# A delta-rule attention stage: loads and stores issued singly behind levels of the inversion, weights in parts, key norms one chunk a step

## The diff under test

The sums for the norms are taken one chunk a step and six chunks ahead, and the small operations after them are spread over the next places of the same step, without the operation that follows each wait. The loads of a step are issued one by one, each once a level of the preparation is done; the ten stores of a step's output are issued in three groups in the step after; the weights `w_in` and `w_sg` are cut into nine parts, and these and the three small tensors are issued one a step, the last in step 11. Two buffers of one chunk replace one of three chunks.

```diff
-        k_all = sb("k_all", [P, NB, 2 * SD])
-        ssq = sb("ssq", [P, 2 * NB, SL])
+        k_all = sb("k_all", [P, 2, 2 * SD])
+        ssq = sb("ssq", [P, 2, 2 * NB, SL])
...
+        weight_parts = [(to[:, c, :], src[:, c, :]) for to, src in weights[:2] for c in range(to.shape[1])] + weights[2:]
...
-            def load_k_all(nb):
-                if nb:
-                    sp.wait_ge(summed, nb)
-                sp.dma_start(k_all[:], k_tok[:, NB * nb:NB * nb + NB, :]).then_inc(k_all_in, 16)
+            def load_k_all(c):
+                if c >= 2:
+                    sp.wait_ge(summed, c - 1)
+                sp.dma_start(k_all[:, c % 2, :], k_tok[:, c, :]).then_inc(k_all_in[c % 2], 16)
...
-            def store_y(i):
-                for t in HALVES:
-                    sp.wait_ge(y_read[t], i + 1)
+            def store_y(i, some):
+                if some.start is None:
+                    for t in HALVES:
+                        sp.wait_ge(y_read[t], i + 1)
                 y = y_sb[:].rearrange("p t (l a) c -> p (t l) a c", l=n.B // 2)
                 x = xT[:].rearrange("p k (b s) -> p k b s", b=n.B)
-                for rows, p, to, k in pieces:
+                for rows, p, to, k in pieces[some]:
                     sp.dma_start(x[to, k, :, 1 + i * C:1 + i * C + C], y[rows, :, p, :]).then_inc(y_stored, 16)
+
+            def after_join(q, lv):
+                sp.wait_ge(join_ready[1], NL * q + lv + 1)
 
             load_k_dim(0)
             load_k_all(0)
             sp.dma_start(coef[:], dram["beta"].rearrange("p (i h) -> p i h", h=SL)).then_inc(beta_in, 16)
+            load_k_all(1)
             for to, name in ((upper, "upper"), (id32, "id32"), (id16, "id16"), (minus_id16, "minus_id16"),
                              (pair_mask, "pair_mask"), (level_mask, "level_mask")):
                 sp.dma_start(to[:], dram[name]).then_inc(consts_in, 16)
+            load_k_all(2)
             load_k_dim(1)
             load_v_row(0)
-            load_k_all(1)
+            load_k_dim(2)
+            load_k_all(3)
+            load_k_all(4)
             sp.wait_ge(q_zeroed, 2)
             load_q_dim(0)
             load_k_row(0)
-            load_k_dim(2)
             load_v_row(1)
-            load_q_dim(1)
-            load_k_row(1)
-            for to, src in weights:
-                sp.dma_start(to, src).then_inc(keep["weights_in"], 16)
+            load_k_all(5)
+            load_k_all(6)
+            third = len(pieces) // 3
+
             for i in range(NS):
-                if i % NB == 1 and i // NB + 2 < NS // NB:
-                    load_k_all(i // NB + 2)
+                ahead = i + 1 < NS
+                if i:
+                    store_y(i - 1, slice(None, third))
+                if 0 < i and ahead:
+                    for e in LANES:
+                        sp.wait_ge(rhs_ready[e], i)
+                    load_v_row(i + 1)
+                if ahead:
+                    after_join(i + 1, 1)
+                    load_q_dim(i + 1)
+                if i:
+                    store_y(i - 1, slice(third, 2 * third))
+                if ahead:
+                    after_join(i + 1, 2)
+                    load_k_row(i + 1)
+                if i:
+                    store_y(i - 1, slice(2 * third, None))
 
                 for e in LANES:
                     sp.wait_ge(scores_done[e], i + 1)
                 if i + KB < NS:
                     load_k_dim(i + KB)
-                if i + 2 < NS:
-                    load_q_dim(i + 2)
-                    load_k_row(i + 2)
-                    for e in LANES:
-                        sp.wait_ge(rhs_ready[e], i + 1)
-                    load_v_row(i + 2)
-                store_y(i)
+                if ahead:
+                    after_join(i + 1, 4)
+                    if i + AHEAD + 1 < NS:
+                        load_k_all(i + AHEAD + 1)
+                for to, src in weight_parts[i:i + 1]:
+                    sp.dma_start(to, src).then_inc(keep["weights_in"], 16)
+            for to, src in weight_parts[NS:]:
+                sp.dma_start(to, src).then_inc(keep["weights_in"], 16)
+            store_y(NS - 1, slice(None, None))
             sp.wait_ge(y_stored, NST * NS)
 
         @block.gpsimd
@@ -297,38 +324,55 @@
             nc.vector.memset(xT[:].rearrange("p k (b s) -> p k b s", b=n.B)[:, :, :, 0:1], 0.0)
             dve.wait_ge(beta_in, 16)
 
-            def norms(nb):
+            def total(c):
+                dve.wait_ge(squared, c + 1)
+                nc.vector.tensor_reduce(ssq[:, c // NB % 2, 2 * (c % NB):2 * (c % NB) + 2, :],
+                                        k_all[:, c % 2, :].rearrange("p (l h d) -> p l h d", l=2, d=n.D), op=ALU.add,
+                                        axis=AX).then_inc(summed, 1)
+
+            def lengths(nb):
+
                 some = slice(2 * NB * nb, 2 * NB * (nb + 1))
 
-                def done(ins, k):
-                    ins.then_inc(coef_step, 1)
+                def after(k):
                     dve.wait_ge(coef_step, nb * 10 + k)
-                    nc.vector.memset(wait_here[:], 0.0)
-
-                def total():
-                    dve.wait_ge(squared, nb + 1)
-                    nc.vector.tensor_reduce(ssq[:], k_all[:].rearrange("p i (l h d) -> p (i l) h d", l=2, d=n.D), op=ALU.add,
-                                            axis=AX).then_inc(summed, 1)
-
-                def newton():
+
+                def first_part():
                     dve.wait_ge(rooted, nb + 1)
-                    done(nc.vector.tensor_tensor(tmp[:], root[:], root[:], ALU.mult), 1)
-                    done(nc.vector.tensor_tensor(tmp[:], tmp[:], ssq[:], ALU.subtract), 2)
-                    done(nc.vector.tensor_scalar(length[:], root[:], 2.0, 2e-6, ALU.mult, ALU.add), 3)
-                    done(nc.vector.reciprocal(inverse[:], length[:]), 4)
-
-                def finish():
-                    done(nc.vector.tensor_tensor(tmp[:], tmp[:], inverse[:], ALU.mult), 5)
-                    done(nc.vector.scalar_tensor_tensor(length[:], root[:], 1e-6, tmp[:], ALU.add, ALU.subtract), 6)
+                    nc.vector.tensor_tensor(tmp[:], root[:], root[:], ALU.mult).then_inc(coef_step, 1)
+                    nc.vector.tensor_scalar(length[:], root[:], 2.0, 2e-6, ALU.mult, ALU.add).then_inc(coef_step, 1)
+
+                def second_part():
+                    after(2)
+                    nc.vector.tensor_tensor(tmp[:], tmp[:], ssq[:, nb % 2], ALU.subtract).then_inc(coef_step, 1)
+                    nc.vector.reciprocal(inverse[:], length[:]).then_inc(coef_step, 1)
+
+                def third_part():
+                    after(4)
+                    nc.vector.tensor_tensor(tmp[:], tmp[:], inverse[:], ALU.mult).then_inc(coef_step, 1)
+
+                def fourth_part():
+                    after(5)
+                    nc.vector.scalar_tensor_tensor(length[:], root[:], 1e-6, tmp[:], ALU.add, ALU.subtract).then_inc(coef_step, 1)
+
+                def fifth_part():
+                    after(6)
                     nc.vector.tensor_copy(norm[:, some, :], length[:])
-                    done(nc.vector.reciprocal(inverse[:], length[:]), 7)
-
-                def coefficients():
-                    done(nc.vector.tensor_tensor(tmp[:], inverse[:], inverse[:], ALU.mult), 8)
-                    done(nc.vector.tensor_tensor(coef[:, some, :], tmp[:], coef[:, some, :], ALU.mult), 9)
-                    done(nc.vector.tensor_scalar(coef_neg[:, some, :], coef[:, some, :], -1.0, None, ALU.mult), 10)
-
-                return total, newton, finish, coefficients
+                    nc.vector.reciprocal(inverse[:], length[:]).then_inc(coef_step, 1)
+
+                def sixth_part():
+                    after(7)
+                    nc.vector.tensor_tensor(tmp[:], inverse[:], inverse[:], ALU.mult).then_inc(coef_step, 1)
+
+                def seventh_part():
+                    after(8)
+                    nc.vector.tensor_tensor(coef[:, some, :], tmp[:], coef[:, some, :], ALU.mult).then_inc(coef_step, 1)
+
+                def eighth_part():
+                    after(9)
+                    nc.vector.tensor_scalar(coef_neg[:, some, :], coef[:, some, :], -1.0, None, ALU.mult).then_inc(coef_step, 1)
...
             def step(i, advance=True, prepare=True):
                 q = i + 1
-                parts = norms(i // NB + 1) if advance and i % NB == 0 and i + NB < NS else ()
+                parts = lengths(i // NB + 1) if advance and i % NB == 0 and i + NB < NS else []
+
+                def part():
+                    if parts:
+                        parts.pop(0)()
+
                 if prepare:
                     each(join, q, 0)
+                part()
                 if advance:
                     each(residual, i)
+                part()
                 if prepare:
                     each(join, q, 1)
+                part()
                 if advance:
```

(51 more changed lines are left out.)

## The program it belongs to

```python
# attention: B, H, S, D = 4, 8, 768, 48
k_n = k / (np.linalg.norm(k, axis=-1, keepdims=True) + 1e-06)
for t in range(S):
    kt, vt, bt = (k_n[:, :, t], v[:, :, t], beta[:, :, t, None])
    y[:, :, t] = np.einsum('bhd,bhde->bhe', q[:, :, t], state)
    v_old = np.einsum('bhde,bhd->bhe', state, kt)
    state = state + bt[:, :, :, None] * np.einsum('bhd,bhe->bhde', kt, vt - v_old)
x = y.transpose(0, 2, 1, 3).reshape(B, S, H * D)
# token mixing: h = gelu(x @ w_in), one half normalised, times w_sg over tokens, gate, @ w_out, + x
# channel mixing: shift by one token, relu(xk @ w_k) ** 2 @ w_v, times sigmoid(xr @ w_r)
```

## The kernel as it stood

| quantity | value |
|---|---|
| time, median of 3 (lowest to highest) | 906.35 us (904.51 to 907.48) |
| profiled execution: time, span | 906.39 us, 904.6 us |
| busy share of the span: PE, DVE, ACT, POOL | 85%, 58%, 40%, 26% |
| granted TensorE clock, whole span | 0.93 of full speed |
| stretch 150 to 180 us: PE busy, DVE busy, matmuls, PEclk | 21.63 us, 21.81 us, 645, 0.77 |
| stretch 180 to 210 us: the same | 26.17 us, 21.75 us, 904, 0.89 |
| ScalarE at the end of the stage: three `w_in` copies | from 352.92 us, 2.93 us |
| the first instructions of the next stage that use the output | 370.94 us |

### Its profile

The page is one execution under the profiler, slowest core; times in us unless marked ns, Lnnn a source line. Parts: engine busy times, 40 slices in busy tenths (PEclk is TensorE's granted clock), DMA queues, the critical chain, the costliest instruction groups (busy, mean ns, idle before and its releaser), DMA issues. The chain is left out here.

```text
span 904.6 us, 25863 instructions
## 1 busy us (share of the span) xinstructions
PE 770.8 (85%) x11048; PEld 702.9 (78%) x11048; DVE 527.4 (58%) x910; ACT 359.2 (40%) x642; POOL 235.9 (26%) x209
## 2 busy tenths in 40 slices
PE   1686877787679787499999999999489999999998
PEld 0575767676568776388888888888489999999998
DVE  5587767876768765653363353443684565456642
ACT  6552546344545455441241331321144343344332
POOL 4755645366436650320020010110420000000000
PEclk9997899788888899799999999999679999999999
DMA  8722443234423231240000000000000000000000
GB/s 229 250 79 72 96 97 90 72 86 96 96 77 68 52 79 21 57 161 1 1 0 0 0 0 0 0 1 1 0 1 27 1 26 26 26 13 13 26 26 26
DMA packets 36763, 45.09 MB, mean 50 GB/s; under 512 B 22720, under 2 KB 28096, under 8 KB 36672
## 3 DMA queue, kind: packets, MB, share of 16 engines
q1 hardware_dynamic: 36672, 43.73, 17.5%
HBM read 34.28 MB, written 4.72 MB: 43 GB/s over the span
## 5 line engine op out<-in xcount | busy, mean ns | idle before, releaser
L354 DVE TENSOR_TENSOR joined<-bank,level_mask 128x512 f16<-128x512 f32 x144 | 93.1, 689 | 38.7 <-PE bank L552 38.5
L246 POOL TENSOR_TENSOR ib<-neg_b,id 64x512 f16<-64x512 f32 x48 | 61.5, 1281 | 110.6 <-DVE neg_b L338 107.7
L460 ACT ACTIVATE inv<-bank 128x512 f16<-128x512 f32 x96 | 53.0, 597 | 84.1 <-PE bank L566 84.1
L464 ACT ACTIVATE inv_t<-bank 128x512 f16<-128x512 f32 x120 | 65.6, 608 | 30.5 <-PE bank L570 30.5
L720 PE MATMUL bank<-xk_hi,w_k_hi 128*128 128x384 f32 x192 | 65.8, 343 | 12.4 <-DVE xk_lo L1352 12.4
L961 POOL TENSOR_TENSOR rstd<-vareps,neg_half 128x1 f32<-128x1 f32 x24 | 23.7, 987 | 195.4 <-DVE vareps L983 195.4
L1304 DVE TENSOR_TENSOR sq<-kr 128x384 f32<-128x384 f32 x64 | 38.5, 603 | 54.0 <-ACT kr L1216 53.9
L1216 ACT ACTIVATE kr<-bank 128x384 f32<-128x384 f32 x64 | 31.2, 490 | 96.7 <-PE bank L722 96.7
L720 PE MATMUL bank<-w_in_hi,x_tile_hi 128*128 128x512 f32 x144 | 57.9, 402 | 13.7 <-DVE x_tile_lo L971 13.7
L720 PE MATMUL bank<-k_hi,w_v_hi 128*128 128x384 f32 x192 | 64.9, 338 | 4.1 <-DVE k_lo L1309 4.1
L722 PE MATMUL bank<-xk_hi,w_k_lo 128*128 128x384 f32 x192 | 65.3, 340 | 0.0
(11 more groups left out here) (150 smaller groups left out, 2007.2 us busy)
## 6 DMA issues: line engine op xcount, KB each, us to landing
k_row<-in_k_row SPq DMA_DIRECT2D x12, 512.0 KB, 6.2
k_dim<-in_k_dim SPq DMA_DIRECT2D x24, 192.0 KB, 3.8
k_all<-in_k_tok SPq DMA_DIRECT2D x4, 1152.0 KB, 5.6
v_row<-in_v_row SPq DMA_DIRECT2D x12, 384.0 KB, 6.4
q_dim<-in_q_dim SPq DMA_DIRECT2D x24, 192.0 KB, 5.1
out_dram<-o_sb SPq DMA_DIRECT2D x8, 576.0 KB, 2.9
xT<-y_sb SPq DMA_DIRECT2D x72, 48.0 KB, 2.2
raw<-in_w_sg SPq DMA_DIRECT2D x1, 2304.0 KB, 20.0
```

Of the source, the lines that this page charges most:

```text
L246: nc.gpsimd.tensor_tensor(ib16[q % 2][half(t), e, :, half(t)], neg_b[half(t), e], id32[half(t), half(t)].unsqueeze(1).to_broadcast([C, SL, ...
L354: nc.vector.tensor_tensor(blocks(joined[lv][:, e], lv, 0), packed(bank_a[e], lv), mask, ALU.mult).then_inc(join_ready[e], 1)
L460: nc.scalar.activation(blocks(inv[:, e], lv, 0), packed(bank_a[e], lv), ACT.Copy).then_inc(inv_ready[e], 1)
L464: nc.scalar.activation(blocks(inv_t[q % 2][:, e], lv, 1), packed(bank_b[e], lv), ACT.Copy).then_inc(invt_ready[e], 1)
```

## Forecast, written ahead of the run

In the attention stage no engine is full; a step is a chain of waits between TensorE, VectorE and ScalarE. Norms 12 + loads 4 - prologue 1.5 - end 3 = 11.5 us gained, giving 895 us, between 882 and 906.

## Timing with the edit

The kernel now needs 2.5% less time.

The changed kernel takes 882.46 us (median of 4 runs, 880.95 to 883.93) against 905.43 us (903.77 to 907.48) before: ratio 0.975, 95% interval 0.972 to 0.978, about 23 us less. The forecast was 895 us, 11.5 us less. The profiled execution has a span of 880.2 us where it had 904.6.

The account below looks back on a forecast made before the run.

Parts of the forecast that it names:

- A norm step is 7.7 us longer than a plain one, 23 us in all.: Attention stage, before the change: plain step about 25.8 us, norm step 33.5 us; norms cost three times 7.7 us, 23 us.
- 3 us a norm step and 2 us over the plain steps remain of the norm work.: VectorE in the attention steps: 9 us and 2 us of the norms' 23 us remain after the change, 12 us gained.
- Spreading the loads gives 4 us.: TensorE's "issue" waits before products of keys with the state, 13.5 us in six steps: spread loads give back 4 us.
- The prologue is 1.5 us later.: Prologue of the attention stage: the two early sums delay it by about 1.5 us.
- The end is 3 us later, because ScalarE waits for the last small weight.: Stage end: ScalarE's w_in copies wait for the last small weight, the last output copy stands behind them: about 3 us later.
- The other side: Every step: late spread loads and stores or held-up TensorE instructions cost 1.5 us in each of 12 steps, 912 us; slower 0.10.

## Afterwards

### Why the direction was right and the size half of what it was

The main cause of the 23 us is the block of small operations on VectorE: eleven operations on 48 columns with their waits, 5.5 us long, which stood ahead of the work that the next step waits for, in three steps. With only this block put back into the changed kernel it took 902.6 us instead of 882.5, a ratio to the kernel before of 0.995 instead of 0.975: 18 us. The second cause is the loads. With the norms changed and the loads of a step still issued in one bundle the ratio was 0.986; spreading loads, stores and weights as well made it 0.975, 10 us more. The parts overlap and do not add up: the change of the norms gave 13 us without the spread loads and 20 us beside them, the spread loads 2 us without the change of the norms and 10 us beside it.

Against the forecast of 11.5 us, 8 us were missed in the norm work that was thought to remain and 6 us in the loads. Both errors go the same way, so the direction was no luck of terms that cancel, though 882.5 us lies only just inside the range of 882 to 906.

Point by point, as the prediction had it:

1. "A norm step is 7.7 us longer than a plain one, 23 us in all." Right, a little high. In the kernel before, the three intervals between scores that hold norms are 33.0 us each and the other seven 26.1 us in the mean: 6.9 us a step, 21 us in all. In the changed kernel the same three are 25.2 us and the others 25.9 us, so all of it is gone.

2. "3 us a norm step and 2 us over the plain steps remain of the norm work." This is the term that failed. It took 11 us off the gain. With all norm work behind chunk 2 left out, the changed kernel took 880.4 us, a ratio of 0.971 instead of 0.975: 0.4%, about 3 us, is all that the work cost, and the two intervals touch. VectorE is busy about three quarters of a step and waits for TensorE behind most levels. An operation of 0.2 to 1.15 us put among them goes into the waits. The forecast counted a part of the durations as if they still stood on the path, although it had said that VectorE often waits there.

3. "Spreading the loads gives 4 us." Mechanism right, size too small: beside the changed norms it gave 10 us. TensorE stops in the middle of a group of matmuls while a step's bundle of loads keeps the DMA engines 93% to 99% busy. In the kernel with the norms changed and the bundle kept, leaving the bundle out (the first chunks are used again) brought the pauses at the two products behind it, scores with updates and keys with the state, from 26.5 to 8.4 us and the kernel from 895.8 to 872.8 us. The prediction knew the pauses at one product only (13.5 us) and left out what a pause does to the clock: behind a pause of 4.04 us the granted clock went from 1.00 to 0.50, which is 1.2 GHz instead of 2.4. Over the steps the clock rose from 0.86 to 0.91, and TensorE's busy time for the same matmuls fell from 219.3 to 212.9 us.
4. "The prologue is 1.5 us later." It was 0.2 us later. The two early sums took 1.81 us together, in a part of the prologue where VectorE waited 2.0 and 2.5 us for GpSimd, and the first scores came at 59.6 us instead of 59.4.

5. "The end is 3 us later, because ScalarE waits for the last small weight." It was 2 us: from the last scores to the next stage 14.1 us against 12.2, and 12.1 with the weights issued earlier. The last step itself was 1.7 us longer too, but not for this wait: it was 19.5 us with the weights early and 19.7 without, against 18.0 before the change. Issuing the weights earlier, two parts a step, did not make the kernel faster (886.0 us); the first six intervals were 5 us longer in its profile.

6. The other side, loads that come late or hold up TensorE's instructions by 1.5 us in every step, 912 us (its own terms make 913: 18 us on top of 895): did not come. The changed kernel moves more in the steps (107 GB/s against 85) and pauses less at the two products (12.9 us against 20.9). In slices of 1 us its DMA engines are at 85% or more for 29 us and for at most 2 us on end, where it was 59 us and up to 6 us on end.

What stays open is why the spread loads gave 10 us beside the changed norms and 2 us without them. The pauses at the two products go the same way: spreading took them from 26.5 to 12.9 us beside the changed norms, and from 20.9 to 17.1 us without. So a good part of the difference lies in the kernel with the norms alone, whose pauses were longer than before any change. Its bundle also holds a chunk of keys in the first steps, and its profile is that of its slowest execution; neither was tried apart. The spread loads also bring the 2 us at the end with them, whether the norms are changed or not.

### What to carry to other kernels

Where no engine is full, price a chain of small operations by what stands behind it: here one block ahead of awaited work cost its whole length in every such step (5.8 us for 5.5 us of work), and cut into pieces at places where its engine waits it cost almost nothing. Read TensorE's waits for "issue" beside the DMA share and the granted clock: a bundle of loads can stop TensorE though it waits for none of their data, because its instructions come late, and the clock was at half behind such a pause. When work is taken from farther ahead, check what its first load stands behind in the queue: 4.1 MB of weights ahead of one 384 KB chunk made ScalarE wait 8.4 us in the prologue, though only about 4 us of it were left in the kernel's time.

### What the runs showed of the hardware

- In ten profiles each of the 112 pauses of TensorE over 1 us without a releaser (60 to 335 us) ended 1.2 to 1.7 us behind the end of a 16.4 KB packet of the instruction queue.
- A pause of 4.04 us in TensorE was followed by a granted clock of 0.50 for about 4 us, one of 2.40 us in the changed kernel by 0.50 for about 10 us. With such pauses nearly gone, the mean clock of the span was 0.959, with them 0.924.
- Operations on 48 columns of VectorE that took about 0.20 us in the prologue took 1.14 to 1.19 us in the blocks of two kernels while GpSimd was at work (not each of them), and 0.20 us again in the same blocks once GpSimd had ended. One GpSimd operation took 1.2 us there (four in 4.82 us). That GpSimd is the reason was not tried.
- With 93% to 99% of the DMA engines' time taken, the pauses of TensorE reached 4 us; in the kernel without the bundle none at the two products was over 1.3 us.
